# Dense down product turned round in a fused attention and expert kernel: w_out stationary, 512 tokens moving, output kept transposed

**Profile.** How to read it: one execution, slowest core, us unless ns; L and a number is a source line. 1 busy time by engine, 2 the same in 40 slices (tenths; PEclk the granted TensorE clock), 3 DMA queues, 4 the chain that set the end, 5 groups by cost and what they waited for, 6 DMA issues and landing times.

```text
span 1061.9 us, 15866 instructions
## 1 busy us (share of the span) xinstructions
PE 1016.3 (96%) x6678; PEld 934.0 (88%) x6678; DVE 450.4 (42%) x922; ACT 332.6 (31%) x605; POOL 271.0 (26%) x162
## 2 busy tenths in 40 slices
PE   5998787899999999999999999999999999999998
PEld 4877576889999999999999998999999999999998
DVE  7999686332322222222222226634434344343333
ACT  6765352122222212122222215323333333333332
POOL 1004444645143240607070533301102011010000
PEclk9999798989999999999999999999999999999999
DMA  9998425343314131414233232101101011010000
GB/s 348 402 394 307 178 75 219 111 168 108 108 56 160 48 132 43 162 49 138 79 108 108 75 119 87 54 7 60 31 30 45 15 45 45 1 60 1 30 1 30
DMA packets 34347, 112.50 MB, mean 106 GB/s; under 512 B 4448, under 2 KB 20960, under 8 KB 29536
## 3 DMA queue, kind: packets, MB, share of 16 engines
q0 software_dynamic: 10032, 60.56, 16.2%
q1 hardware_dynamic: 24240, 50.88, 13.5%
HBM read 76.82 MB, written 34.60 MB: 105 GB/s over the span
## 4 chain that ended last, share of the span: by engine, by line
PE 87%; DVE 6%; issue 3%; DMA 1%; ACT 1%; another core or an unknown queue 1%; POOL 1%; SPq 0%; POOLq 0%; DVEq 0%; ACTq 0%
PE bank L1002 20%; PE bank L1064 19%; PE bank L1052 19%; PE bank L1027 18%; PE bank L984 2%; PE bank L942 1%; PE bank L891 1%; DVE am L1243 1%; PE bank L900 1%; PE bank L1023 1%; PE bank L1022 1%; PE bank L929 1%; PE bank L920 1%; PE bank L1039 1%
## 5 line engine op out<-in xcount | busy, mean ns | idle before, releaser
L1426 DVE SCALAR_TENSOR_TENSOR g_lo<-bank,g_hi 128x384 fp32r<-128x384 f32 x128 | 71.4, 558 | 329.2 <-ACT g_hi L679 323.5
L1064 PE MATMUL bank<-slots,g_hi 128*128 128x384 f32 x768 | 196.4, 336 | 0.0
L1027 PE MATMUL bank<-slots,g_hi 128*128 128x384 f32 x768 | 196.4, 336 | 0.0
L679 ACT ACTIVATE g_hi<-bank 128x384 fp32r<-128x384 f32 (+1 forms) x128 | 66.3, 518 | 362.4 <-PE bank L1023 183.5
L1002 PE MATMUL bank<-dx_hi,slots 128*128 128x448 f32 (+1 forms) x768 | 173.6, 362 | 2.1 <-DVE dx_lo L1418 1.2
L1052 PE MATMUL bank<-dx_hi,slots 128*128 128x512 f32 x576 | 150.6, 396 | 0.6 <-DVE dx_lo L1613 0.6
L1064 PEld LDWEIGHTS bank<-slots,g_hi 128*128 128x128 f32 x768 | 141.2, 188 | 8.2
L1002 PEld LDWEIGHTS bank<-dx_hi,slots 128*128 128x128 f32 x768 | 138.2, 191 | 9.0 <-DVE dx_lo L1418 1.6
L1027 PEld LDWEIGHTS bank<-slots,g_hi 128*128 128x128 f32 x768 | 139.4, 188 | 2.5 <-DVE d_out L1596 0.2
L1064 PE MATMUL bank<-slots,g_lo 128*128 128x384 f32 x384 | 129.6, 337 | 0.0
L1027 PE MATMUL bank<-slots,g_lo 128*128 128x384 f32 x384 | 128.9, 336 | 0.0
(11 more groups left out here) (138 smaller groups left out, 1134.0 us busy)
## 6 DMA issues: line engine op xcount, KB each, us to landing
raw_w<-w_all POOLq DMA_DIRECT2D x20, 1536.0 KB, 6.7
qk<-qk_t SPq DMA_DIRECT2D x11, 1024.0 KB, 8.2
expert_rows<-raw_w POOLq DMA_DIRECT2D x6, 1536.0 KB, 10.6
xg<-expert_rows SPq DMA_DIRECT2D x16, 576.0 KB, 4.1
expert_outs<-d_out SPq DMA_DIRECT2D x48, 192.0 KB, 2.0
vt<-v_pad SPq DMA_DIRECT2D x12, 512.0 KB, 8.8
ft<-f_t SPq DMA_DIRECT2D x11, 512.0 KB, 6.4
out<-d_out SPq DMA_DIRECT2D x24, 192.0 KB, 1.9
```

The source lines that it names most:

```text
L679: nc.scalar.activation(g_hi[:, s % 2, 0:n], pDH[s % 2][:, 0:n], ACT.Relu).then_inc(m_hhi, 1)
L1027: done = mm(pD[j][:, 0:D], g_part[:, s % 2, first:first + P], w_part, start=c == 0 and q == 0, stop=c == FK - 1 and q == 2)
L1064: done = mm(pD[j][:, 0:D], g_part[:, s % 2, j * P:(j + 1) * P], slots[:, at:at + D], start=c == 0 and n == 0, stop=c == FC - 1 and n == 2)
L1426: done = vec.scalar_tensor_tensor(g_lo[:, s % 2, 0:whole], pDH[s % 2][:, 0:whole], 0.0, g_hi[:, s % 2, 0:whole].bitcast(F32), ALU.max, ALU ...
```

**Timings so far.**

- timed runs, median of 3: 1053.56 us (1052.8 to 1054.55)
- profiled execution, its own time: 1063.68 us
- its span, first to last instruction: 1061.9 us
- PE busy: 1016.3 us, 96%
- DVE busy: 450.4 us, 42%
- ACT busy: 332.6 us, 31%
- POOL busy: 271.0 us, 26%
- mean granted clock of TensorE: 0.986

**Reference program.**

```python
x = attention(q, k, v, f_logit)      # 3072 tokens x 384
x = experts(x)                       # top 2 of 8, 384 -> 1024 -> 384
h = x @ w_in                         # (3072, 384) @ (384, 2048)
g = h - np.tanh(h)
return (g @ w_out).astype(np.float32)   # (3072, 2048) @ (2048, 384)
```

**Patch.** The down product changes sides. The stationary operand is now a block of w_out, 128 features x 128 outputs, and the moving one is g, 128 features x 512 tokens. The result has outputs on the partitions and tokens in the columns: 3 banks (DK), each full with 512 columns, in place of 4 with 384. The three parts come in the order w high with g high, w high with g low, w low with g high. `d_out` keeps its place and size and is read as 3 x 512 (`columns`). `out` in device memory becomes (384, 3072) and is transposed on the host after the kernel. Copies and stores are 3 a block of 512 columns; ACT has the banks 0 and 2, DVE bank 1, and `copied(b, j)` counts them.

```diff
+def copied(b, j):
+
+    return b * ((DK + 1 - j % 2) // 2) + j // 2 + 1
...
+        columns = d_out[:, :, :].rearrange("p j d -> p (j d)").rearrange("p (k c) -> p k c", c=TB)
...
             for b in range(BLOCKS):
-                for j in range(TILES):
-                    sp.wait_ge((d_y_act, d_y_dve)[j % 2], b * (TILES // 2) + j // 2 + 1)
-                    t = b * TILES + j
-                    sp.dma_start(out[t * P:(t + 1) * P, :], d_out[:, j, :]).then_inc(out_stored, 16)
-            sp.wait_ge(out_stored, NT * 16)
+                for j in range(DK):
+                    sp.wait_ge((d_y_act, d_y_dve)[j % 2], copied(b, j))
+                    sp.dma_start(out[j * P:(j + 1) * P, b * TB:(b + 1) * TB], columns[:, j, :]).then_inc(out_stored, 16)
+            sp.wait_ge(out_stored, BLOCKS * DK * 16)
...
             def d_results(b, j):
-                act.wait_ge(d_y_ps, b * TILES + j + 1)
+                act.wait_ge(d_y_ps, b * DK + j + 1)
                 if b >= 1:
-                    act.wait_ge(out_stored, ((b - 1) * TILES + TILES) * 16)
-                nc.scalar.activation(d_out[:, j, :], pD[j][:, 0:D], ACT.Copy).then_inc(d_y_act, 1)
+                    act.wait_ge(out_stored, b * DK * 16)
+                nc.scalar.activation(columns[:, j, :], pD[j][:, :], ACT.Copy).then_inc(d_y_act, 1)
...
             def d_down_chunk(s):
                 b, c = divmod(s, FC)
                 pe.wait_ge(d_glo, s + 1)
-                for j in range(TILES):
+                for j in range(DK):
                     if c == 0 and b >= 1:
-                        pe.wait_ge((d_y_act, d_y_dve)[j % 2], (b - 1) * (TILES // 2) + j // 2 + 1)
-                    for n, (g_part, lo) in enumerate(((g_hi, 0), (g_hi, 1), (g_lo, 0))):
-                        at = SLOT + lo * PART + c * D
-                        done = mm(pD[j][:, 0:D], g_part[:, s % 2, j * P:(j + 1) * P], slots[:, at:at + D],
+                        pe.wait_ge((d_y_act, d_y_dve)[j % 2], copied(b - 1, j))
+                    for n, (g_part, lo) in enumerate(((g_hi, 0), (g_lo, 0), (g_hi, 1))):
+                        at = SLOT + lo * PART + c * D + j * P
+                        done = mm(pD[j][:, :], slots[:, at:at + P], g_part[:, s % 2, :],
                                   start=c == 0 and n == 0, stop=c == FC - 1 and n == 2)
                     if c == FC - 1:
                         done.then_inc(d_y_ps, 1)
...
             def d_results(b, j):
-                dve.wait_ge(d_y_ps, b * TILES + j + 1)
+                dve.wait_ge(d_y_ps, b * DK + j + 1)
                 if b >= 1:
-                    dve.wait_ge(out_stored, ((b - 1) * TILES + TILES) * 16)
-                vec.tensor_copy(d_out[:, j, :], pD[j][:, 0:D]).then_inc(d_y_dve, 1)
+                    dve.wait_ge(out_stored, b * DK * 16)
+                vec.tensor_copy(columns[:, j, :], pD[j][:, :]).then_inc(d_y_dve, 1)
...
-    out = nc.dram_tensor("out", (N, D), F32, kind="ExternalOutput").ap()
+    out = nc.dram_tensor("out", (D, N), F32, kind="ExternalOutput").ap()
...
-    return result.results[0]["out"]
+    return np.ascontiguousarray(result.results[0]["out"].T)
```

More of the change, by code:

```diff
@@ L208, in build @@
         assert (2 * 2 * DK + 4) * TB + TILES * D >= NT * D
+        columns = d_out[:, :, :].rearrange("p j d -> p (j d)").rearrange("p (k c) -> p k c", c=TB)
+        assert DK * TB == TILES * D
         early = ExitStack()
@@ L789, in d_g_high @@
                     if c == FC - 1:
-                        act.wait_ge(d_y_ps, (b + 1) * TILES)
+                        act.wait_ge(d_y_ps, (b + 1) * DK)
                     else:
@@ L825, in _ @@
                 if b >= 1 and c == 1:
-                    for j in range(0, TILES, 2):
+                    for j in range(0, DK, 2):
                         d_results(b - 1, j)
-            for j in range(0, TILES, 2):
+            for j in range(0, DK, 2):
                 d_results(BLOCKS - 1, j)
@@ L1668, in _ @@
                 if b >= 1 and c == 1:
-                    for j in range(1, TILES, 2):
+                    for j in range(1, DK, 2):
                         d_results(b - 1, j)
-            for j in range(1, TILES, 2):
+            for j in range(1, DK, 2):
                 d_results(BLOCKS - 1, j)
```

**Outcome.** New time over old: 0.9905, so faster.

The changed kernel takes 1043.11 us (median of 4 runs, 1040.63 to 1044.72) against 1053.18 us for the kernel before in the same comparison: a ratio of 0.9905, 95% interval 0.9885 to 0.9926. That is 10.1 us less; the forecast was 9.4 us less. The interval leaves 8 to 12 us.

The account below looks back on a forecast made before the run. PE's own stream was taken to bound the kernel. Terms of -10.06 + 0.6 - 0.08 + 0.04 + 0.1 gave -9.4 us, from 1053.56 to 1044.2 us, with its own range of 1043.2 to 1046.0 (56%).

Parts of the forecast that it names:

- The two causes: In PE's stream: a fixed 13.3 ns per matmul, and 0.040 us (up) or 0.027 us (down) lost at a width change.
- the transient: Slower matmul starts after a width change: 0.040 us in an up behind a down, 0.027 us in a down behind an up.
- 94 steps x 0.107 us: Dense stage, steps with both up and down: each falls from 4.187 to 4.080 us, 10.06 us less in all.
- parts 2 and 3: Dense stage: ups behind 20 transpose groups give back 0.6 us; the kernel's last two downs take 0.08 us less.
- The ups behind transposes: Ups behind the 20 transpose groups keep a transient of 0.030 us each, bounds 0 and 0.040; 0.6 us given back.
- Copies and borders: Copies at the five block borders: ACT 596 ns, DVE 551 to 735 ns, slack 0.5 us or more, no wait.
- The tail: After the last matmul: last copy 0.04 us longer, last store 0.1 us longer, upper bound 1.6 us.
- The rival with 26%: Dense-stage transients stay or are absent in timed runs; only 3.8 us (1049.7) or 2.5 us (1051.0) saved; 26%.
- The rival of columns alone: Up and down matmuls cost 0.4514 ns a column without fixed cost, so time stays at 1053.6 us; 9%.
- The slower rival: In the down, moving g just written costs more per column; at 240 ns a matmul, 5 us more, 1058.7; 5%.

Follow-up runs that it names:

- The second profile: The kernel before, unchanged, profiled once more; that execution took 1053.45 us, against 1063.68 us in its first profile.
- the paired transposes above: The changed kernel with the next block's input transposes made two groups at a time, behind chunks 5 and 9; 1043.94 us, 0.9914 of the kernel before.

**Why the prediction was right.**

- **The two causes.** Both were read off places where PE's stream ran undisturbed, and both held. The step came out at 4.080 us as forecast. That the transient goes by width was an inference from the earlier trace rows; three kernels show it: equal widths in the old layout, no transient; unequal widths in the new one, transients of the old size; one narrow matmul in eighteen, one transient. Why the stream is disturbed stays open.
- **94 steps x 0.107 us.** Exact to what the chain resolves. With parts 2 and 3 the working gave 10.06 - 0.6 + 0.08 = 9.54 us, to the end of the last matmul. The dense stage shrank by 9.46 us to its start, and the last matmul is 0.05 us longer, so 9.41 stands against 9.54. Some of the 0.13 us is in the 20 downs ahead of transposes, 2.05 in place of 2.04 us, for which the sum had no term.
- **The ups behind transposes.** 0.030 us assumed of a possible 0 to 0.040; measured 2.07 - 2.04 = 0.03.
- **Copies and borders.** ACT took 588 ns (596 assumed), DVE 686 ns (551 to 735). No wait of PE at a border.
- **The tail.** Mis-sized: from the start of the last matmul to the end of the span it was 1061.9 - 1058.59 = 3.3 us and is 1040.0 - 1036.44 = 3.6 us, 0.3 us more. About 0.05 of it is the longer last matmul, which the sum has elsewhere; the other 0.27 stand against 0.14. The copy is 0.04 of them (588 for 551 ns), as forecast. The rest, about 0.2, lies behind the copy, where the store stands that lands in 2.1 us (median) for 1.9; 0.1 was forecast.
- **Sum.** 9.46 - 0.3 = 9.1 us less by the profiles, 9.4 forecast, 10.1 between the timed medians with an interval of 0.74% to 1.15%, 8 to 12 us. The kernel with the old order of parts has the same step and gave 8.1 us, so what the timed runs show beyond or short of 9 us is their noise. The measured 1043.11 lies 0.1 us below the forecast's own range of 1043.2 to 1046.0, whose lower end is itself 0.2 us lower than its terms make it (1053.56 - 10.06 - 0.08 = 1043.4); the kernel before was 0.4 us faster in this comparison than the 1053.56 from which the range was built.
- **The rival with 26%.** It rested in part on the 10 us between the profiled and the timed runs of before. The second profile takes this away: they lay ahead of the dense stage, in one execution. With fixed costs alone 3.8 us would have gone, which lies outside the 8 to 12 us of the timed runs. For steps that stay disturbed by the hand-over of banks or by waits, the chain has 2.04 us for up and down alike.
- **The rival of columns alone.** It would have left the time as it was, and 1.00 lies outside the interval of 0.9885 to 0.9926; the kernel with matmuls of 256 has the same columns and takes 22.5 us more.
- **The slower rival.** g as the moving operand streams like dx: nine in 2.04 us, both.

**What to carry to other kernels.**

When TensorE is saturated, compare starts, not busy shares: steady spacing at two widths gives the columns' rate and the fixed cost of a matmul, and each stretch above the steady spacing is a cost of its own that can be looked for. Between two tilings that move the same columns, take the one with fewer and wider matmuls, and look at whether the width stays the same from one product to the next: of the 0.107 us a step, 0.040 were the three matmuls fewer and 0.067 the two transients. The second part depends on the widths; between 512 and 256 it was 0.020 us. Where a profiled execution is longer than the timed runs, profile the same kernel twice before building on the difference.

**What the runs showed of the hardware.**

- A matmul of fp32r operands, each with its own 128-column weight load, costs its columns at 2.4 GHz and 13.3 ns more: 120.0 ns at 256, 173.3 at 384, 226.7 at 512. The constant of 2.5 ns that the Trainium skill ("TensorE: Matmul & The Clock Gate", "Back-to-back issue gap") gives for the warm gap is there that of an isolated matmul, without a budget for weight loads, and it is not what these streams show. What the 13.3 ns are was not tried: all these streams load weights for every matmul, so they may belong to the weight load as well as to the matmul.
- A change of width disturbs the stream, whichever way the roles are. An up of nine at 512 takes 2.07 us in place of 2.04 behind one matmul of 384, behind a down of 256 or behind three transposes, and 2.08 behind a whole down of 384. A down at 384 behind an up of 512 loses 0.027 us; one at 256 loses nothing (2.15 us for 2.16). A disturbance of 0.05 us was also seen once without a change of width. Why the hardware does so stays open; nothing here shows what happens between the weight loads and the matmuls.
- Behind a group of 128-column transposes the next matmul is marked about 0.08 us early in the trace, by the reading of the paired transposes above; single spacings there mislead.
